# Score matmuls of a chunked linear attention as four 64x64 tiles of the array

## The chip, the cores and the metric

The kernel runs on one core of a Trainium2 chip. The metric is the device time of one execution in microseconds (us), taken as the median of three runs.

## The reference

Three stages follow one another. A linear attention with decay (4 batches, 8 heads, 768 positions, head size 48) makes 3072 rows of 384 numbers; a gated layer with eight experts sends each row with a positive skip score through one expert; a last layer of width 2048 follows for all rows. The change touches the attention alone, which is this recurrence:

```python
for t in range(S):
    kt, vt, rt = (k[:, :, t], v[:, :, t], r[:, :, t])
    cur = np.einsum('bhd,bhe->bhde', u[None] * kt, vt)
    y[:, :, t] = np.einsum('bhd,bhde->bhe', rt, state + cur)
    state = w[None, :, :, None] * state + np.einsum('bhd,bhe->bhde', kt, vt)
```

## The kernel before

The attention goes through each batch in 6 chunks of 128 positions, 24 chunks in all (`Fori` over batches, chunks unrolled inside). Inside a chunk a position sees the earlier ones through a 128x128 matrix of scores per head, and the earlier chunks through a carried state. Heads go in four pairs `q`. One head of a pair, `g` = 0, lies on partitions 0 to 47, the other, `g` = 1, on partitions 64 to 111; with padding a pair is 128 partitions. All operands are float32, and one float32 matmul leaves two matmul records in the trace, one for each of two passes, each with its own weight load; a transpose on TensorE leaves one.

TensorE (PE) does the following for chunk `c`, in program order. `scores` (L485 to 493): 8 matmuls, four pairs for `g` = 0 into the PSUM bank `ps_att[0]`, then four for `g` = 1 into `ps_att[1]`; the stationary operand is 48 rows by 128 keys of `kT`, the moving one 48 rows by 128 queries of `rT`. `turn` for the next chunk (L478): 8 transposes of the decayed `r_dec` and `k_dec`. `chunk_kv` (L501): the update of the state. `from_state` (L510): the part of the result that comes from the state (not in a batch's first chunk). `turn_x` of the chunk before (L534). `from_chunk` (L524): masked scores times values, into `ps_y`. `gate` of the chunk before (L541). A batch's last chunk has no `chunk_kv`, and the last chunk of all has no `turn` either.

VectorE (DVE) runs beside it. When `from_chunk` is through, it makes the chunk's rows `x_out` (L392), then, for the next chunk but one, `r_dec` (L327) and `k_dec` (L330), which `turn` waits for. Then it multiplies the scores by the causal mask into `att` (L363, one instruction for each `g`, each waiting for `att_done[g]`), which `from_chunk` waits for. ScalarE copies the transposed `rT` and `kT` out of PSUM (L428, L429), and the next `scores` waits for them. GpSimd multiplies `rk` and `rku` (L284, L287).

All five queues run in the order in which the code stands, with semaphores between them. Routing, experts and the last layer begin when the attention block has ended.

Of the kernel before, what the change touches and what calls it, by code (L numbers as in the profile page):

```python
# [28 lines left out]
P = 128  # L29


def build(nc, r, k, v, w, u, w_skip, w_gate, w1, w2, w_in, w_out, out):
    B, H, S, D = r.shape
    DM = H * D
    PAIRS = H // 2
    SLOT = 64
# [23 lines left out]
    with whole:  # L60
        scope = [whole]

        def sb(name, shape, dt=F32):
            return scope[0].enter_context(nc.sbuf_tensor(name, shape, dt))

        def psum(name, shape, dt=F32):
            return scope[0].enter_context(nc.psum_tensor(name, shape, dt))

        def sem(name):
            return whole.enter_context(nc.semaphore(name))  # L70
# [55 lines left out]
        rT = sb("rT", [P, 2, PAIRS * P])  # L126
        kT = sb("kT", [P, 2, PAIRS * P])
# [10 lines left out]
        ps_att = [psum(f"ps_att{h}", [P, PAIRS * P]) for h in range(2)]  # L138
# [15 lines left out]
        k_pow_ready = sem("k_pow_ready")  # L154
        pool_consts = sem("pool_consts")
        table_step = sem("table_step")

# [3 lines left out]
        def tile_sem(name):  # L163
            tile_sems[name] = sem(name)
            return tile_sems[name]
# [8 lines left out]
        att_done = [tile_sem(f"att_done{g}") for g in range(2)]  # L174
# [14 lines left out]
        def done(i):  # L189
            return i + 1 + LEAD  # L190
# [276 lines left out]
        def _(pe):  # L467
# [14 lines left out]
            def scores(b, c):  # L482
                i = b * NC + c
                pe.wait_ge(rT_ready, done(i))
                pe.wait_ge(kT_ready, done(i))  # L485
                for g in range(2):
                    pe.wait_ge(att_ready[g], done(i - 1))
                    rows = slice(g * SLOT, g * SLOT + D)
                    for q in range(PAIRS):
                        cols = slice(q * P, (q + 1) * P)  # L490
                        mm = nc.tensor.matmul(ps_att[g][:, cols], kT[rows, c % 2, cols], rT[rows, c % 2, cols],
                                              start=True, stop=True)
                    mm.then_inc(att_done[g], 1)

            def chunk_kv(b, c):
                n = c % RING
# [52 lines left out]
            with pe.Fori(0, B) as b:  # L549
                for c in range(NC):  # L550
                    scores(b, c)
                    if c + 1 < NC:
                        turn(b, c + 1)
                        chunk_kv(b, c)
                    else:
                        with pe.If(b < B - 1):
                            turn(b + 1, 0)
                    if c > 0:
                        from_state(b, c)
                        turn_x(b, c - 1)  # L560
                    else:
                        with pe.If(b > 0):
                            turn_x(b - 1, NC - 1)
                    from_chunk(b, c)
                    if c > 0:
                        gate(b, c - 1)
                    else:
                        with pe.If(b > 0):
                            gate(b - 1, NC - 1)
# [938 lines left out]
```

## Time and profile before

| what | value |
|---|---|
| median of 3 runs | 875.32 us (872.24 to 878.29) |
| span of the profiled execution | 864.3 us |
| PE busy in it | 778.2 us, 90% |
| DVE busy in it | 561.6 us, 65% |
| score matmuls in it (L491) | 384 records, 48.4 us, first start 23.0 us, last 230.7 us |
| share of the span by stage, roughly | attention to 238 us, routing to 276, experts to 426, last layer to the end |

Busy time of the PE counts a matmul from its start to a modelled end, so that neighbours overlap, and a stretch that reads as full may be one in which each matmul waits for its turn. The granted clock, PEclk, is a share of the full clock of 2.4 GHz; 0.50 is the lower level of 1.2 GHz. In the attention it is found at both.

### The profile page before, as it was taken

To read this page: it belongs to the slowest core of one execution; us is meant where nothing else is said; L and a number is where in the kernel's file an instruction comes from. 1 tells how busy PE (TensorE), PEld (TensorE's weight loads), DVE (VectorE), ACT (ScalarE), POOL (GpSimd) and SP (SyncE) were. 2 spreads that over 40 slices of the span, in tenths; PEclk is the share of its full clock that TensorE was granted. 3 is DMA by queue.
4 is the path that set the end of the run, shared out by engine and by line. 5 is a ranking of instruction groups with operands and counts; after the bars stand their busy time and mean duration, and the time that the engine had idled before them with its cause. 6 is when DMAs were issued, how large, how long until landed. Compare 5 with 4: busy or idle time off the path is not lost.

```text
span 864.3 us, 13013 instructions
## 1 busy us (share of the span) xinstructions
PE 778.2 (90%) x4652; PEld 723.5 (84%) x4652; DVE 561.6 (65%) x616; ACT 412.8 (48%) x473; POOL 138.3 (16%) x162
## 2 busy tenths in 40 slices
PE   1999899999924999999398999999999999999997
PEld 0999899999824999999377889888898889889986
DVE  7576665656584667676227856776677666775676
ACT  3222222222203554555056657756766567656771
POOL 4354434443211122212000000000000000000000
PEclk9998886968956999999698999999999999999999
DMA  6264644645116576757300101100000010000100
GB/s 125 62 147 98 136 108 99 143 97 129 44 31 225 187 250 199 248 185 245 93 14 1 36 1 37 37 0 36 18 18 28 8 36 0 36 0 1 38 1 36
DMA packets 117880, 69.87 MB, mean 81 GB/s; under 512 B 91113, under 2 KB 112890, under 8 KB 117856
## 3 DMA queue, kind: packets, MB, share of 16 engines
q1 hardware_dynamic: 110736, 58.40, 24.6%
q0 software_dynamic: 2304, 6.23, 2.0%
q10 hardware_dynamic: 4816, 4.93, 1.6%
q8 instruction: 14, 0.23, 0.1%
q14 instruction: 10, 0.08, 0.0%
HBM read 57.82 MB, written 12.58 MB: 81 GB/s over the span
## 4 chain that ended last, share of the span: by engine, by line
PE 44%; DVE 4%; ACT 2%; issue 1%; ACTq 0%; DVEq 0%
PE ps_h L1324 7%; PE ps_h L1326 7%; PE ps_h L1325 7%; PE ps_res L1340 7%; PE ps_res L1341 7%; PE ps_res L1342 7%; PE ps_h L1315 1%; ACT h L1398 1%; DVE n L1452 1%; DVE n L1450 1%; DVE g_lo L1456 1%; ACT e L1402 0%; DVE g_hi L1454 0%; DVE e L1463 0%; DVE n L1467 0%
## 5 line engine op out<-in xcount | busy, mean ns | idle before, releaser
L1340 PE MATMUL ps_res<-wout_hi,g_hi 128*128 128x384 f32 x352 | 120.8, 343 | 4.2 <-DVE g_lo L1442 4.2
L1341 PE MATMUL ps_res<-wout_lo,g_hi 128*128 128x384 f32 x352 | 120.2, 341 | 0.0
L1342 PE MATMUL ps_res<-wout_hi,g_lo 128*128 128x384 f32 x352 | 120.1, 341 | 0.0
L1398 ACT ACTIVATE h<-ps_h 128x512 f32<-128x512 f32 x96 | 56.7, 599 | 130.2 <-PE ps_h L1326 108.7
L1324 PE MATMUL ps_h<-x_hi,win_hi 128*128 128x512 f32 x288 | 114.8, 399 | 1.9 <-DVE x_lo L1428 1.4
L1326 PE MATMUL ps_h<-x_hi,win_lo 128*128 128x512 f32 x288 | 114.7, 398 | 0.0
L1325 PE MATMUL ps_h<-x_lo,win_hi 128*128 128x512 f32 x288 | 114.5, 398 | 0.0
L1463 DVE TENSOR_SCALAR e<-h 128x2048 f32<-128x2048 f32 x24 | 29.5, 1228 | 86.2 <-ACT h L1398 86.2
L1467 DVE SCALAR_TENSOR_TENSOR n<-e 128x2048 f32<-128x2048 f32 x24 | 55.0, 2293 | 45.6 <-ACT e L1402 45.6
L1340 PEld LDWEIGHTS ps_res<-wout_hi,g_hi 128*128 128x128 f32 x352 | 66.8, 190 | 5.3 <-DVE g_lo L1442 4.6
L428 ACT ACTIVATE rT<-ps_rT 128x512 f32<-128x512 f32 x24 | 14.3, 597 | 119.0 <-PE ps_kT L478 119.0
L1341 PEld LDWEIGHTS ps_res<-wout_lo,g_hi 128*128 128x128 f32 x352 | 66.9, 190 | 0.7
L1324 PEld LDWEIGHTS ps_h<-x_hi,win_hi 128*128 128x128 f32 x288 | 54.6, 190 | 15.0 <-DVE x_lo L1428 1.8
L1342 PEld LDWEIGHTS ps_res<-wout_hi,g_lo 128*128 128x128 f32 x352 | 66.8, 190 | 0.0
L1326 PEld LDWEIGHTS ps_h<-x_hi,win_lo 128*128 128x128 f32 x288 | 54.5, 189 | 13.2
L1325 PEld LDWEIGHTS ps_h<-x_lo,win_hi 128*128 128x128 f32 x288 | 54.7, 190 | 12.3
L1237 PE MATMUL ps_h<-xe_hi,w_hi 128*128 128x256 f32 x192 | 54.5, 284 | 3.7 <-issue 3.7
L1239 PE MATMUL ps_h<-xe_hi,w_lo 128*128 128x256 f32 x192 | 54.3, 283 | 0.0
L1238 PE MATMUL ps_h<-xe_lo,w_hi 128*128 128x256 f32 x192 | 54.3, 283 | 0.0
L1408 ACT ACTIVATE e<-n,two 128x2048 f32<-128x2048 f32 x24 | 48.3, 2011 | 8.7 <-DVE n L1467 8.4
L1435 DVE TENSOR_TENSOR n<-n,e 128x2048 f32<-128x2048 f32 x22 | 50.2, 2283 | 1.9 <-ACT e L1381 1.9
L1437 DVE TENSOR_TENSOR n<-n,h 128x2048 f32<-128x2048 f32 x22 | 50.4, 2292 | 0.8
(187 smaller groups left out, 1691.7 us busy)
## 6 DMA issues: line engine op xcount, KB each, us to landing
w_in<-in_moe_w SPq DMA_DIRECT2D x18, 1536.0 KB, 6.7
r_in<-in_r SPq DMA_DIRECT2D x24, 192.0 KB, 2.8
k_in<-in_k SPq DMA_DIRECT2D x24, 192.0 KB, 3.4
v_in<-in_v SPq DMA_DIRECT2D x24, 192.0 KB, 3.8
x_rows<-x_out ACTq DMA_DIRECT2D x24, 192.0 KB, 1.9
x<-x_rows SPq DMA_DIRECT2D x6, 768.0 KB, 4.5
out_rows<-res SPq DMA_DIRECT2D x24, 192.0 KB, 1.9
w_stage<-in_moe_w_in SPq DMA_DIRECT2D x24, 128.0 KB, 3.0
```

The costliest lines, as they stand in the source:

```text
L1237: nc.tensor.matmul(dst, w1_hi[:, j, cols], xe_hi[:, j, :], start=(j == 0), stop=False)
L1238: nc.tensor.matmul(dst, w1_hi[:, j, cols], xe_lo[:, j, :], start=False, stop=False)
L1239: mm = nc.tensor.matmul(dst, w1_lo[:, j, cols], xe_hi[:, j, :], start=False, stop=(j == KT - 1))
L1324: nc.tensor.matmul(ps_h2[f][:], win_hi[:, j, cols], x2_hi[:, j, :], start=(j == 0), stop=False)
L1325: nc.tensor.matmul(ps_h2[f][:], win_hi[:, j, cols], x2_lo[:, j, :], start=False, stop=False)
L1326: mm = nc.tensor.matmul(ps_h2[f][:], win_lo[:, j, cols], x2_hi[:, j, :], start=False, stop=(j == KT - 1))
L1340: nc.tensor.matmul(dst, g_hi[:, q % 2, f, toks], wout_hi[:, at, :], start=lead, stop=False)
L1341: nc.tensor.matmul(dst, g_hi[:, q % 2, f, toks], wout_lo[:, at, :], start=False, stop=False)
L1342: mm = nc.tensor.matmul(dst, g_lo[:, q % 2, f, toks], wout_hi[:, at, :], start=False, stop=end)
L1398: nc.scalar.activation(h2[:, q % 2, f, :], ps_h2[f][:], ACT.Copy).then_inc(h2_ready[f], 1)
L1437: nc.vector.tensor_tensor(n2[:, p], n2[:, p], h2[:, p], ALU.mult).then_inc(g_ready, 1)
L1467: nc.vector.scalar_tensor_tensor(n2[:, p], e2[:, p], 2.0, e2[:, p], ALU.add, ALU.mult).then_inc(n_ready, 1)
```

## The change

The 8 score matmuls of a chunk become 16. Each takes half of the keys, 64 columns of `kT`, as its stationary operand, and writes the partitions 0 to 63 or 64 to 127 of its bank. With 48 rows it then takes a tile of 64 by 64 of the array: rows by `g`, columns by `half`. The order is no longer all of `g` = 0 and then all of `g` = 1: for each pair of heads the instructions go over the four tiles. The wait for both `att_ready` stands ahead of all of them, on an instruction of its own that adds to a new semaphore, `pe_go`, which nobody reads. Both `att_done` come with the last two matmuls.

```diff
-                    rows = slice(g * SLOT, g * SLOT + D)
-                    for q in range(PAIRS):
-                        cols = slice(q * P, (q + 1) * P)
-                        mm = nc.tensor.matmul(ps_att[g][:, cols], kT[rows, c % 2, cols], rT[rows, c % 2, cols],
-                                              start=True, stop=True)
-                    mm.then_inc(att_done[g], 1)
+                pe.sem_inc(pe_go, 1)
+                HALF = P // 2
+                for q in range(PAIRS):
+                    cols = slice(q * P, (q + 1) * P)
+                    for half in range(2):
+                        keys = slice(q * P + half * HALF, q * P + (half + 1) * HALF)
+                        for g in range(2):
+                            rows = slice(g * SLOT, g * SLOT + D)
+                            mm = nc.tensor.matmul(ps_att[g][half * HALF:(half + 1) * HALF, cols],
+                                                  kT[rows, c % 2, keys], rT[rows, c % 2, cols], start=True, stop=True)
+                            if q == PAIRS - 1 and half == 1:
+                                mm.then_inc(att_done[g], 1)
```

On TensorE, in the second chunk of a batch, the order before is this; it goes from the gate of the chunk before over the scores to the transposes for the next chunk:

```order
L541 MATMUL ps_gate<-gate_w,xT 128x9 x3
L491 MATMUL ps_att0<-rT,kT 128x128 [waits att_ready0,kT_ready,rT_ready]
L491 MATMUL ps_att0<-rT,kT 128x128 x3
L491 MATMUL ps_att1<-rT,kT 128x128 [waits att_ready1]
L491 MATMUL ps_att1<-rT,kT 128x128 x3
L473 REGISTER_ALU
L478 MATMUL ps_rT<-ident,r_dec 128x128 [waits kT_ready,rT_ready,dec_ready]
```

The same place with the change, where the sixteen matmuls are drawn together in a row without their buffer numbers; two neighbours write `ps_att[0]` and `ps_att[1]` in turn:

```order
L548 MATMUL ps_gate<-gate_w,xT 128x9 x3
L497 MATMUL ps_att<-rT,kT 64x128 [waits att_ready1,att_ready0,rT_ready,kT_ready]
L497 MATMUL ps_att<-rT,kT 64x128 x15
L474 REGISTER_ALU
L479 MATMUL ps_rT<-ident,r_dec 128x128 [waits kT_ready,rT_ready,dec_ready]
```

What moved is the second `att_ready`, from the middle of the scores to their start; what stands ahead of the scores and behind them is as it was.

In a batch's last chunk TensorE has, with the change, a branch behind the scores, under which the next batch's first transposes stand; the last chunk of all goes over them to `from_state` (L517):

```order
L497 MATMUL ps_att<-rT,kT 64x128 [waits att_ready1,att_ready0,rT_ready,kT_ready]
L497 MATMUL ps_att<-rT,kT 64x128 x15
L563 COMPARE_AND_BRANCH
L474 ISA
L475 REGISTER_ALU [waits dec_ready]
L479 MATMUL ps_rT<-ident,r_dec 128x128 [waits kT_ready,rT_ready]
L479 MATMUL ps_rT<-ident,r_dec 128x128 x3
L479 MATMUL ps_kT<-ident,k_dec 128x128 x4
L563 UNCONDITIONAL_BRANCH
L513 REGISTER_ALU
L517 MATMUL ps_y<-state,rT 128x96 [waits x_ready,state_ready]
```

Nothing moved there beside the scores themselves.

## Rows read from the trace of the kernel before

**Rows 1.** The page: span of the profiled execution.

```profile
span 864.3 us, 13013 instructions
```

**Rows 2.** Waits on PE from 16 to 238 us: total us, times, longest.

```profile
PE ps_rT L478 <- DVE k_dec L330: 11.2, 17, 1.8
```

**Rows 3.** Timeline of one chunk: start, us, engine, line, what, xcount, [idle before].

```profile
120.05 1.71 PE L491 MATMUL ps_att<-rT,kT 48*128 48x128 f32 x16
120.84 1.34 DVE L330 TENSOR_TENSOR k_dec<-k_in,k_pow 128x384 f32<-128x384 f32 x1
122.43 1.00 PE L478 MATMUL ps_rT<-ident,r_dec 128*128 128x128 f32 x4 [0.67 <-DVE k_dec L330]
```

**Rows 4.** Timeline of PE, narrow windows: score records at full, then half clock.

```profile
120.05 0.48 PE L491 MATMUL ps_att<-rT,kT 48*128 48x128 f32 x2
120.05 0.71 PE L491 MATMUL ps_att<-rT,kT 48*128 48x128 f32 x4
120.38 0.72 PE L491 MATMUL ps_att<-rT,kT 48*128 48x128 f32 x7
...
139.72 0.79 PE L491 MATMUL ps_att<-rT,kT 48*128 48x128 f32 x2
139.72 1.22 PE L491 MATMUL ps_att<-rT,kT 48*128 48x128 f32 x4
```

**Rows 5.** Timeline: chunk without an idle PE, whole at half clock.

```profile
139.72 3.09 PE L491 MATMUL ps_att<-rT,kT 48*128 48x128 f32 x16
140.62 0.55 DVE L330 TENSOR_TENSOR k_dec<-k_in,k_pow 128x384 f32<-128x384 f32 x1
142.74 0.47 PE L478 MATMUL ps_rT<-ident,r_dec 128*128 128x128 f32 x1
```

**Rows 6.** The same of the chunk before it, a batch's first.

```profile
128.62 2.48 PE L491 MATMUL ps_att<-rT,kT 48*128 48x128 f32 x16
129.22 0.55 DVE L330 TENSOR_TENSOR k_dec<-k_in,k_pow 128x384 f32<-128x384 f32 x1
131.04 1.11 PE L478 MATMUL ps_rT<-ident,r_dec 128*128 128x128 f32 x4
```

**Rows 7.** The same of the second batch's first chunk.

```profile
76.90 2.00 PE L491 MATMUL ps_att<-rT,kT 48*128 48x128 f32 x16
77.54 0.55 DVE L330 TENSOR_TENSOR k_dec<-k_in,k_pow 128x384 f32<-128x384 f32 x1
78.83 1.11 PE L478 MATMUL ps_rT<-ident,r_dec 128*128 128x128 f32 x4
```

**Rows 8.** The first two chunks of all: `k_dec` and the transposes behind the scores.

```profile
23.79 1.08 DVE L330 TENSOR_TENSOR k_dec<-k_in,k_pow 128x384 f32<-128x384 f32 x1
25.98 0.47 PE L478 MATMUL ps_rT<-ident,r_dec 128*128 128x128 f32 x1
34.43 0.55 DVE L330 TENSOR_TENSOR k_dec<-k_in,k_pow 128x384 f32<-128x384 f32 x1
35.89 0.47 PE L478 MATMUL ps_rT<-ident,r_dec 128*128 128x128 f32 x1
```

**Rows 9.** Timeline: what follows the scores of the last chunk, with no idle time.

```profile
230.90 0.80 PE L510 MATMUL ps_y<-state,rT 128*128 128x96 f32 x5
```

**Rows 10.** Stretches: us, busy PE, PEld, DVE, ACT, POOL, PEclk, DMA share, GB/s.

```profile
78.17:81.58 3.41, 3.41 (x17) 3.19 (x17) 1.30 (x2) 1.26 (x4) 2.55 (x4) 0.50 0.91 209
81.58:88.41 6.83, 5.01 (x48) 4.80 (x47) 5.92 (x8) 1.52 (x4) 4.68 (x5) 1.00 0.49 103
129.37:146.43 17.06, 17.06 (x87) 16.59 (x85) 7.65 (x13) 4.00 (x9) 6.87 (x8) 0.50 0.53 122
76.90:128.62 51.72, 47.71 (x375) 46.44 (x374) 34.38 (x53) 13.23 (x30) 22.68 (x24) 0.87 0.53 122
128.62:183.23 54.61, 52.42 (x375) 51.11 (x374) 33.34 (x53) 13.23 (x30) 22.30 (x24) 0.78 0.50 115
```

**Rows 11.** Timeline of PE: the shortest idle time before the transposes.

```profile
159.89 0.33 PE L478 MATMUL ps_rT<-ident,r_dec 128*128 128x128 f32 x1 [0.48 <-DVE k_dec L330]
```

More of the change, by code:

```diff
@@ L156, in build @@
         table_step = sem("table_step")
+        pe_go = sem("pe_go")
         LEAD = RING
```

## The prediction, made before the run

> **What bounds the kernel now.** The page gives a span of 864.3 us [rows 1]; the median of the runs is 875.32 us, so 11.0 us lie around the span, and I keep them. The scores are issued from 23 to 231 us alone, in the attention, and routing begins when that block ends. So I ask what sets the end of each of the 24 chunks, and read in this order: who waited for whom, one chunk in order of time, then every place where the score matmuls are followed at once by other work of TensorE.
>
> The list of waits says that TensorE stood before the transposes 17 times, 11.2 us in all, for `k_dec` of VectorE [rows 2]. One of the 17 is the very first transposes, ahead of any scores. In the other 16 the scores were through before `k_dec` was. In such a chunk [rows 3] the scores run from 120.05 to 121.76, `k_dec` ends at 122.18, and the transposes start at 122.43, after 0.67 us of idle time. The shortest of these idle times is 0.48 us [rows 11]. There the chunk goes from `from_chunk` over `x_out`, `r_dec` and `k_dec` on VectorE to the transposes; gate and scores lie beside it.
>
> In seven chunks it is the other way round: the transposes start with no idle time behind the scores, and `k_dec` has long ended. These are the first two chunks of all [rows 8], the first of the second batch [rows 7], the first two of the third batch [rows 6, 5], and the first two of the fourth, which repeat those of the third to 0.02 us. In all of them the clock was at the lower level during the scores or part of them: 16 records take 3.09 us there [rows 5] and 1.71 at full clock [rows 3]. The last chunk has no transposes behind its scores, and goes on with no idle time [rows 9]. So the change can gain in eight chunks, and has at most its own idle time to lose in each of the other sixteen before it costs anything.
>
> **What a score stage costs now.** At full clock two records of one row group take 0.48 us from first start to end, four 0.71, a step of 0.115 us for each further one; at half clock 0.79 and 1.22, a step of 0.215 [rows 4]. Sixteen in one file would take 0.48 + 14 x 0.115 = 2.09 us, but they take 1.71 [rows 3]. So `g` = 1 already runs beside the end of `g` = 0: in the thick of it seven records lie within 0.72 us [rows 4], where one file would take 0.48 + 5 x 0.115 = 1.06. What the change can add is that both row groups start together, and that two column halves run beside each other.
>
> **What it costs after.** Each of four tiles gets four matmuls, eight records. A record streams the same 128 queries as before, so I leave its step as it was, although the weights are half as wide. If the four tiles run side by side the stage takes 0.48 + 6 x 0.115 = 1.17 us at full clock, 0.54 less, and 0.79 + 6 x 0.215 = 2.08 at half clock, 1.01 less. No row shows two column tiles, so I bound this. From above (the halves of a row group queue behind each other, the row groups still overlap): sixteen records in a file, 2.09 and 0.79 + 14 x 0.215 = 3.80 us, which is 0.38 and 0.71 more than now. From below I let the shorter weight load give nothing. I take the side by side value, since the one pair of tiles that rows show does overlap.
>
> Records double, to 32 a chunk. The densest stretch has seven starting within 0.72 - 0.27 = 0.45 us, 0.075 each [rows 4]; were that the issue limit and not the two files' own steps (two files at 0.115 give 0.058), 32 would take 31 x 0.075 + 0.27 = 2.6 us, 0.9 more than now at full clock. I take no limit, and keep that as a bound. The added instruction with its two waits costs nothing: `from_chunk` of the chunk before, earlier in TensorE's order, has already waited for both `att`. Behind it stand scores and transposes, and it is ready before them. `att_done` for `g` = 0 now comes with the last matmul, 1.17 us after the first; VectorE is in `k_dec` until 2.13 us after it [rows 3]. At half clock it comes after 2.08 us, about when VectorE begins the mask.
>
> **The sum, chunk by chunk.** The transposes cannot start sooner than 0.25 us after `k_dec` (122.18 to 122.43) [rows 3]; what a chunk gains is the smaller of the stage's gain and of the way down to that.
> - Sixteen chunks with idle time: nothing. The gain only makes the idle time longer, and TensorE is then late by VectorE's chain as now.
> - First chunk of all: `k_dec` ends at 24.87, so 25.12 instead of 25.98: 0.86. The second: 35.23 instead of 35.89: 0.66 [rows 8].
> - First of batch two: 78.34 instead of 78.83: 0.49 [rows 7].
> - First of batches three and four: of the eight records per tile about six start before the clock falls at 129.37 [rows 10], the others at 0.215; the stage ends after some 1.5 us instead of 2.48: 0.95 each, just under the 1.02 that `k_dec` leaves [rows 6].
> - Second of batches three and four: 1.01 each (`k_dec` leaves 1.32) [rows 5].
> - Last chunk: 0.54.
>
> Together 0.86 + 0.66 + 0.49 + 2 x 0.95 + 2 x 1.01 + 0.54 = 6.5 us, at an unchanged clock.
>
> The clock is the second term. In batch two it fell to 1.2 GHz at 78.17 with 0.73 us of scores left, then came transposes and `chunk_kv`, and it was back at 2.4 GHz at 81.58 [rows 7, 10]. In batch three it fell with 1.73 us of scores left, and stayed at 1.2 GHz from 129.37 to 146.43; batch four does the same. From first scores to next first scores batch two takes 51.72 us and batch three 54.61 [rows 10], 2.89 more. With the change some 0.75 us of scores would be left at 129.37, which is batch two's case. I take batch two's length for both, and then, as there, 0.49 for the first chunk. That makes 1.52 (batch one) + 0.49 + 2 x (2.89 + 0.49) + 0.54 = 9.3 us, and 875.3 - 9.3 = **866.0 us**.
>
> **The rivals.**
> *The column halves queue.* Sixteen records in a file for each row group. The sixteen idle times of 0.48 and more hide the 0.38 us; half clock costs 0.71 in four chunks, some 0.65 in three, and 0.38 in the last: 5 us, 880. For it speaks that no row shows column tiles overlap; against it, that TensorE takes up `g` = 1 while `g` = 0 still has records waiting [rows 4].
>
> *Each record's weight load is uncovered (slower).* The second record of a file comes 0.21 us after the first at full clock (0.48 - 0.27), against a step of 0.115 later: a load that nothing covers. If two halves of one row group could not load beside each other's matmul, all sixteen of a row group would step so: 15 x 0.21 + 0.27 = 3.4 us at full clock, 1.7 more than now and 1.1 beyond the idle time, in sixteen chunks 18; at half clock 15 x 0.37 + 0.42 = 6.0, 2.9 more in four chunks; about 2.2 in three, 1.7 in the last: some 38 us, 913. It decides from a step of about 0.135 us, where the idle times are used up and the other eight chunks cost 9 us. The Trainium skill, page "TensorE: Matmul & The Clock Gate", section "Part 3: Packing small matmuls — row/col tiling", says that a weight load overlaps a running matmul only if its row group is another one; taken by the letter this rival follows, and the sum would be 913 instead of 866. No run so far has two column tiles, and its table in the same section reports column tiles that gain.
>
> *The clock falls oftener (slower).* TensorE idles longer in sixteen chunks. A batch that goes batch three's way instead of two's costs 2.89 us; more than 1% needs four of them with nothing gained elsewhere. Against it: the work per chunk is the same.
>
> *No difference.* The issue limit of 0.075, or a chain that I take for hidden, eats the gain: 875, 872 to 878.
>
> **Chances.** Side by side as forecast, with the clock's help or without: 0.62. Halves queue 0.17, loads uncovered 0.05, clock 0.08, no difference 0.08. Since a measurement of this kernel tells no less than 1%, 8.75 us, from no change, the forecast's own spread is split: with the clock's term it is just over that, without it 6.5. If the clock also rises sooner in batch one, where both first chunks run at half, it gives about 2.9 more, and the short spells at half clock in the middle of the batches may shift too: down to 857. Above, the range goes to the queueing halves, 880. Faster by over 1%: 0.43 (two thirds of the forecast's chance); within 1%: 0.43; slower: 0.14.
>
> **What would show it.** Right: a score stage of about 1.2 us at full clock and 2.1 at half; idle times before the transposes of about 1.0 us in the warm chunks instead of 0.5; batches three and four at about 51 us. The halves queue if the stage takes 2.1 us at full clock; loads are uncovered if it takes over 3. Wrong by the clock, if the stages are as short as said and the batches are not; wrong by the path, if the transposes wait for something other than `k_dec`.

## The result and the profile after

The changed kernel takes 847.5 us (844.3 to 850.1), the kernel before beside it 873.9 us (872.2 to 878.3): a ratio of 0.9704, 95% interval 0.9645 to 0.9762. It is faster by 26 us where I had forecast 9, and it lies 9.5 us below the lower end of my range.

The page's first line for the changed kernel, and its view of the core (span, mean granted clock), with the same line of the kernel before in the second fence:

```profile
span 846.0 us, 13805 instructions
core 0: 846.0 us, clock 0.951
```

```profile
core 0: 864.3 us, clock 0.928
```

The two profiled spans differ by 18.3 us, not by 26. The profiled execution of the changed kernel was timed at 847.8 us, so 1.8 us lie around its span, not the 11 that I had taken for the kernel before. With 1.8 us the profiled execution of the kernel before took about 866 us, which is quick for it: in the series below it was run 33 times more, at 856.2 to 885.3 us, median 872.3.

The waits of the attention, of which the row in [rows 2] is the old one, and one chunk at full clock in order of time, which answers to [rows 3]. The last two lines, from narrow windows, only show where the next scores start:

```profile
PE ps_rT L479 <- DVE k_dec L331: 25.2, 20, 2.2
```

```profile
98.00 1.10 PE L497 MATMUL ps_att<-rT,kT 48*64 48x128 f32 x32
98.78 1.34 DVE L331 TENSOR_TENSOR k_dec<-k_in,k_pow 128x384 f32<-128x384 f32 x1
100.18 0.66 PE L479 MATMUL ps_rT<-ident,r_dec 128*128 128x128 f32 x4 [1.08 <-DVE k_dec L331]
...
105.65 0.56 PE L497 MATMUL ps_att<-rT,kT 48*64 48x128 f32 x12
114.95 0.56 PE L497 MATMUL ps_att<-rT,kT 48*64 48x128 f32 x12
```

The 32 score records take 1.10 us instead of 1.71, the transposes start 0.06 us after the end of `k_dec`, and TensorE stands idle for 1.08 us where it stood for 0.5 to 0.7 in most chunks. It now waits for `k_dec` 20 times for 25.2 us, instead of 17 times for 11.2. From these scores to the next ones (105.65) it is 7.65 us; the next chunk, to 114.95, takes 9.30, because the clock falls in it. The kernel before also took 7.65 us for a chunk at full clock, from the start below to the 120.05 of [rows 3]:

```profile
112.40 0.37 PE L491 MATMUL ps_att<-rT,kT 48*128 48x128 f32 x1
```

The stretches of the changed kernel, with PEclk third from the end, show that fall, two others, and a stretch between falls; then the four batches:

```profile
60.47:63.89 3.42, 3.42 (x19) 3.42 (x17) 1.22 (x3) 1.08 (x2) 0.33 (x1) 0.50 0.92 228
84.37:87.78 3.41, 3.41 (x18) 3.41 (x18) 0.84 (x2) 1.08 (x2) 0.00 (x0) 0.50 0.38 116
87.78:108.26 20.48, 17.14 (x222) 16.36 (x221) 16.19 (x25) 5.47 (x13) 11.26 (x12) 1.00 0.54 120
108.26:111.67 3.41, 3.41 (x19) 3.41 (x18) 1.24 (x3) 1.08 (x2) 0.39 (x1) 0.50 0.76 200
```

```profile
22.97:74.03 51.06, 46.08 (x462) 44.24 (x462) 33.29 (x53) 12.45 (x29) 23.40 (x24) 0.93 0.48 110
74.03:121.88 47.85, 40.89 (x472) 39.34 (x471) 34.04 (x53) 13.24 (x30) 23.16 (x24) 0.93 0.57 132
121.88:169.70 47.82, 40.88 (x471) 39.33 (x470) 34.11 (x53) 13.23 (x30) 23.18 (x24) 0.93 0.57 132
169.70:217.50 47.80, 41.39 (x472) 39.57 (x471) 32.40 (x51) 12.64 (x29) 20.81 (x22) 0.93 0.41 100
```

The second and third batch take 47.85 and 47.82 us at a PEclk of 0.93, where [rows 10] had 51.72 at 0.87 and 54.61 at 0.78. The two stretches of 17 us at 1.2 GHz, at the start of batches three and four, are gone. Of the short falls, of 3.4 us each, batch two has two where it had four; over the attention, from the first clock record on, there are eight where there were nine. The last chunk's scores start at 210.61 us instead of 229.26, so the whole profiled difference of 18 us arose in the attention. The clock records begin only at 40.6 us before and 36.6 us after the change, at full clock; the mean clock, and the 0.93 of the first batch, count the time ahead of them as full too.

### The profile page after: what moved, and what is told of

Same layout as the page of the kernel before. It is cut to its first block, busy times and chain, and to the rows that moved or that the text cites. A ratio compares the mean times of both kernels' runs of the same rounds, so it can differ in the third digit from the quotient of the medians.

```text
span 846.0 us, 13805 instructions
## 1 busy us (share of the span) xinstructions
PE 744.3 (88%) x5036; PEld 688.8 (81%) x5036; DVE 562.6 (66%) x616; ACT 412.8 (49%) x473; POOL 140.5 (17%) x162
## 4 chain that ended last, share of the span: by engine, by line
PE 45%; DVE 4%; ACT 2%; issue 1%; ACTq 0%; DVEq 0%
PE ps_h L1333 7%; PE ps_h L1331 7%; PE ps_h L1332 7%; PE ps_res L1347 7%; PE ps_res L1348 7%; PE ps_res L1349 7%; PE ps_h L1322 1%; ACT h L1405 1%; DVE n L1459 1%; DVE n L1457 1%; DVE g_lo L1463 1%; ACT e L1409 0%; DVE g_hi L1461 0%; DVE e L1470 0%; DVE n L1474 0%
## 5 line engine op out<-in xcount | busy, mean ns | idle before, releaser
L1182 ACT ACTIVATE h_hi<-ps_h 128x512 fp32r<-128x512 f32 x32 | 19.2, 600 | 65.7 <-PE ps_h L1246 63.8
```

## The experiments

The theories. **A**: what counts is that both row groups start together; the key halves add nothing. **B**: the column tiles carry the gain. And for the clock, which by the split further down gave most of it: **C**, busy work in TensorE's idle time holds the clock up, against others that stand with the runs. All were run beside the kernel before, in three series in which it had medians of 872.3 (e1 to e4), 871.2 (e5 to e7) and 874.5 us (e8, e9); times are medians of all executions, since that kernel scatters.

| kernel | us (range) | mean granted clock, median |
|---|---|---|
| before (33 executions in these series) | 872.3 (856.2 to 885.3) | 0.917 |
| changed | 847.5 (844.3 to 850.1) | 0.950 |
| e1 row groups in turn, no halves | 848.5 (847.7 to 848.9) | 0.943 |
| e2 halves in the old order | 902.9 (901.8 to 903.4) | 0.872 |
| e3 changed, 4 fill matmuls | 838.6 (835.8 to 838.7) | 0.966 |
| e4 before, 2 fill matmuls | 866.6 (858.3 to 870.2) | 0.929 |
| e5 before, 4 fill matmuls | 866.4 (863.4 to 872.4) | 0.941 |
| e6 e1, 4 fill matmuls | 838.7 (838.0 to 843.4) | 0.965 |
| e7 changed, 2 fill matmuls | 837.2 (835.8 to 840.9) | 0.960 |
| e8 e1, scores later | 865.2 (860.9 to 870.0) | 0.927 |
| e9 e1, scores twice | 842.6 (840.7 to 843.7) | 0.962 |

**e1: the rotation without the halves.**

```diff
+                pe.sem_inc(pe_go, 1)
+                for q in range(PAIRS):
+                    cols = slice(q * P, (q + 1) * P)
+                    for g in range(2):
+                        rows = slice(g * SLOT, g * SLOT + D)
+                        mm = nc.tensor.matmul(ps_att[g][:, cols], kT[rows, c % 2, cols], rT[rows, c % 2, cols],
+                                              start=True, stop=True)
...
```

> The key halves are left away: 8 score matmuls a chunk as before, each over all 128 keys, but going over the two row groups in turn (pair by pair, g = 0 then g = 1), with both waits ahead. Theory A (what counts is that both row groups start together; the halves add nothing): each row group still has eight records, so the stage takes about 1.11 us at full clock, as the changed kernel's does, and the time is the changed kernel's 847.5, within 4. Theory B (the column halves carry the gain, by their overlap or by keeping the clock up): the stage is no shorter than 1.4 us, or it is and the clock falls as often as before; the time is over 858.

It took 848.5 us, 1.0 above the changed kernel. One chunk of it in order of time, and its second batch:

```profile
97.49 1.16 PE L494 MATMUL ps_att<-rT,kT 48*128 48x128 f32 x16
99.68 0.55 PE L479 MATMUL ps_rT<-ident,r_dec 128*128 128x128 f32 x3 [1.02 <-DVE k_dec L331]
```

```profile
73.52:121.36 47.84, 41.24 (x375) 40.00 (x375) 34.06 (x53) 13.23 (x30) 23.15 (x24) 0.93 0.57 132
```

The sixteen records take 1.16 us, and the batch 47.84, as in the changed kernel to 0.01 us. Theory A stands: a row group had eight records before, and a tile has eight after. But for 0.06 us, all that the change does to the stage is to let the second row group start with the first, and a new order of the old matmuls does that too. The wait for the second `att_ready` moved ahead in e1 as well, and no run moves it alone; `from_chunk` has waited for both by then.

**e2: the halves without the rotation.** Eight matmuls of `g` = 0 over its two column tiles, then `g` = 1, each group behind its own wait on an instruction of its own.

```diff
                 for g in range(2):
                     pe.wait_ge(att_ready[g], done(i - 1))
+                    pe.sem_inc(pe_go, 1)
...
+                        for half in range(2):
+                            keys = slice(q * P + half * HALF, q * P + (half + 1) * HALF)
...
```

> The key halves without the rotation over row groups: 16 score matmuls a chunk, all eight of g = 0 first (its two column tiles in turn), then all of g = 1, each group behind its own wait. Theory A: the halves of g = 0 run beside each other, but g = 1 is taken up late again, when only a few records of g = 0 still wait; the stage takes 1.5 to 1.8 us at full clock, and the time is near the kernel before, 866 to 876. Theory B: column tiles alone give most of the gain, stage 1.2 us or less, time under 855.

The stage is near the old one, as theory A had it, but the time is not: 902.9 us, 30 more than before. Its scores wholly at half clock and in a chunk in which the clock falls, then four stretches and its third batch:

```profile
85.26 2.89 PE L496 MATMUL ps_att<-rT,kT 48*64 48x128 f32 x32
115.22 2.33 PE L496 MATMUL ps_att<-rT,kT 48*64 48x128 f32 x32
```

```profile
105.67:112.49 6.82, 6.82 (x49) 6.49 (x44) 3.29 (x5) 1.08 (x2) 2.32 (x2) 0.50 0.66 153
112.49:115.91 3.42, 3.42 (x42) 3.40 (x44) 2.57 (x5) 1.10 (x3) 1.66 (x3) 1.00 0.00 1
115.91:122.73 6.82, 6.82 (x49) 6.49 (x43) 3.20 (x5) 1.09 (x2) 2.23 (x2) 0.50 0.66 153
122.73:126.15 3.42, 3.42 (x42) 3.40 (x44) 2.75 (x5) 1.10 (x3) 1.66 (x3) 1.00 0.01 1
```

```profile
146.71:208.16 61.45, 61.03 (x472) 58.81 (x471) 33.56 (x53) 13.23 (x30) 22.92 (x24) 0.64 0.44 102
```

At half clock the scores take 2.89 us, where the kernel before takes 3.09 [rows 5] and the changed one 1.98; no chunk has them wholly at full clock, so the 1.5 to 1.8 us that theory A expects there was not measured. Each row group has sixteen records, and one file of sixteen would need 3.80 us at half clock, so the two column tiles of one row group do run beside each other. But the clock falls in the middle of the scores of nearly every chunk, and 6.82 of each 10.24 us are at 1.2 GHz. The PEclk of the batch is 0.64, and it takes 61.45 us. So 64-column tiles do not hold the clock up, and the changed kernel's work in another order takes 55 us more.

**e3 and e4: busy work in the idle time.** The fill is a product of the identity with itself into PSUM columns that nobody reads, behind the scores: four matmuls in the changed kernel, two in the kernel before.

```diff
+            def fill(n):
+                for _ in range(n):
+                    nc.tensor.matmul(ps_xT[:, DM:512], ident[:], ident[:], start=True, stop=True)
...
                     scores(b, c)
+                    fill(4)
```

> The changed kernel with four matmuls of the identity by itself behind each chunk's scores, written to PSUM columns that nobody reads: 8 records, about 0.9 us at full clock, into the idle time of 1.09 us ahead of the transposes. Theory C (the clock falls because of that idle time; each fall costs a chunk 1.65 us, 9.30 instead of 7.66): the falls in the middle of the batches go, and with 8 of them the time is about 834. Theory D (the clock depends on something else): the falls stay, and the time is 847 to 853, since only the chunks without idle time get longer.

> The kernel before with two such matmuls behind each chunk's scores, 0.45 us into its idle time of about 0.5 us. Theory C (what the change saved is mostly time at the lower clock, and busy work in the idle time would have saved it too): under 862 without any change to the scores. Theory D (the shorter score stage itself is what keeps the clock up): 872 to 880, and the long spells at 1.2 GHz at the start of the third and fourth batch stay.

A chunk of e3, in which the fill ends where the transposes start, and its second batch; then the second and third batch of e4:

```profile
47.75 1.10 PE L497 MATMUL ps_att<-rT,kT 48*64 48x128 f32 x32
48.79 1.16 PE L554 MATMUL ps_xT<-ident 128*128 128x128 f32 x8
49.95 0.66 PE L479 MATMUL ps_rT<-ident,r_dec 128*128 128x128 f32 x4
```

```profile
70.01:115.72 45.71, 43.92 (x520) 41.85 (x519) 34.44 (x53) 13.22 (x30) 22.86 (x24) 1.00 0.60 138
```

```profile
74.15:123.20 49.05, 49.02 (x399) 47.74 (x398) 34.27 (x53) 13.23 (x30) 22.66 (x24) 0.90 0.56 128
123.20:179.65 56.45, 55.24 (x399) 53.79 (x399) 34.34 (x53) 13.23 (x30) 22.66 (x24) 0.79 0.49 111
```

In e3 PEclk is 1.00 through the batch, which takes 45.71 instead of 47.85 us, and the kernel takes 838.6: 8.9 faster than the changed one for work that nobody needs. Theory C holds there; I had said 834, without the little that the fill itself puts on the path. In e4 it does not hold. The kernel before had almost no idle time left with two fills, and its third batch was still at 0.79; 866.6 us lies between the two numbers expected. Its range, and that of e5 below, lie within the range of the kernel before, so the 5 us or so that fill gains there by the medians are not clear of that kernel's scatter.

**e5, e6 and e7: more fill before, the rotation alone with fill, less fill after.** The same edit with four matmuls in the kernel before (e5), four in e1 (e6), two in the changed kernel (e7).

> The kernel before with four matmuls of the identity behind each chunk's scores, 0.9 us at full clock, about 0.4 us more than its idle time there. Theory C (the length of a batch goes by its time at 1.2 GHz, and enough busy work holds the clock up, with staggered scores too): PEclk 1.00 through the attention, and the time is e3's 838.6 plus some 0.4 us in each of 24 chunks, about 849, although the scores are as slow as before. Theory E (the staggered score stage itself lets the clock fall, whatever stands behind it): falls as in e4, 862 to 885.

> Row groups in turn without the key halves (as in e1), with four matmuls of the identity behind each chunk's scores (as in e3). Theory A (the halves add nothing): e3's 838.6, within 3, and the clock stays up. Theory B (the 64-column tiles help to hold the clock): falls come back, 845 or more.

> The changed kernel with two matmuls of the identity behind each chunk's scores: 0.45 us, which leaves 0.6 us of idle time in place of 1.09, about what the kernel before has. Theory C with the idle time as the only cause: the kernel before falls oftener with that idle time, so the falls stay, 845 to 850. Theory C with the work of the whole stretch between one chunk's from_chunk and the next transposes as the cause: fewer falls than the changed kernel's two in a batch, 838 to 845.

A chunk of e5 at full clock, then a batch of it with falls and a stretch without; then the second batch of e6 and of e7:

```profile
76.52 1.71 PE L491 MATMUL ps_att<-rT,kT 48*128 48x128 f32 x16
78.16 1.16 PE L547 MATMUL ps_xT<-ident 128*128 128x128 f32 x8
79.16 0.60 PE L478 MATMUL ps_rT<-ident,r_dec 128*128 128x128 f32 x4
```

```profile
128.12:182.06 53.94, 53.19 (x423) 51.94 (x422) 34.29 (x53) 13.22 (x30) 22.65 (x24) 0.87 0.51 117
182.06:214.30 32.24, 31.49 (x285) 30.75 (x284) 23.68 (x37) 9.47 (x22) 15.95 (x18) 1.00 0.56 130
```

```profile
71.09:116.81 45.72, 44.15 (x423) 42.50 (x422) 34.42 (x53) 13.24 (x30) 22.83 (x24) 1.00 0.59 138
```

```profile
70.80:115.38 44.58, 41.24 (x495) 39.16 (x494) 33.76 (x53) 13.24 (x30) 23.18 (x24) 1.00 0.62 141
```

e5 went as theory E said: 866.4 us. In the stretch at 1.00, the first four chunks of batch four, the third and the fourth take 8.05 and 8.04 us (from 198.23 over 206.28 to 214.32), 0.4 more than 7.65, as the fill's excess would have it; but elsewhere the clock falls, with no idle time between scores and transposes. e6 is e3 again without the halves (838.7; 45.72 us a batch): theory A once more. e7 shows that 0.45 us of fill is enough to hold the clock at 1.00 in the second and third batch; in the fourth it falls once, at 176.91 us. Such a batch takes 44.58 us, 1.13 less than e3's, all of it in the first two chunks of the batch (85.39 - 70.80 instead of 85.74 - 70.01). At 837.2 us it is the fastest kernel of the study, with e3 and e6, whose ranges overlap its own, and faster than both given kernels. It also rules out that the idle time alone decides: TensorE is idle for 51.72 - 47.71 = 4.0 us of the kernel before's second batch [rows 10] and for 3.3 us of e7's, and by the same difference for 0.4 us in e2's third batch, where PEclk is lowest.

**e8: the same dense scores, later.** In a batch's first five chunks the scores of e1 wait for `r_dec`, so that the idle time lies ahead of them.

```diff
...
                 pe.sem_inc(pe_go, 1)
+                if c + 1 < NC:
+                    pe.wait_ge(r_dec_ready, done(i + 1))
+                    pe.sem_inc(pe_go, 1)
...
```

> Row groups in turn without halves (as e1), but in a batch's first five chunks the scores wait for r_dec, so that the 1.1 us of dense scores stand some 0.9 us later and the idle time lies ahead of them instead of behind; the transposes, which wait for k_dec, should not move at full clock. Theory F (what counts for the clock is that the same scores are issued densely): the time is e1's 848.5, within 5, and the clock falls about twice in a batch. Theory G (what counts is where the idle time lies against gate and transposes, not the density): falls become oftener or long spells come back, 858 or more.

A chunk of it at full clock, and its second batch:

```profile
51.81 1.16 PE L499 MATMUL ps_att<-rT,kT 48*128 48x128 f32 x16 [0.94 <-DVE r_dec L329]
52.99 0.84 PE L481 MATMUL ps_rT<-ident,r_dec 128*128 128x128 f32 x4
```

```profile
77.18:128.99 51.81, 44.63 (x374) 43.11 (x375) 34.65 (x53) 13.23 (x30) 22.64 (x24) 0.87 0.53 121
```

865.2 us, so theory G: the stage is as dense as in e1, the idle time 0.94 us instead of 1.02, and yet the batch is at 0.87 and 51.81 us, the kernel before's 51.72. Part of the 17 us over e1 is direct: where the clock is low, late scores end after `k_dec`. But density alone is not what holds the clock.

**e9: the dense scores twice.** Each chunk's matmuls are issued a second time into the same place.

```diff
-                for q in range(PAIRS):
+                for m in range(2 * PAIRS):
+                    q = m % PAIRS
...
```

> Row groups in turn without halves (as e1), with each chunk's 8 score matmuls issued twice over into the same place: a dense stage of about 1.95 us at full clock, which fills the idle time ahead of the transposes with scores, not with full-array matmuls. Theory H (scores on 48 rows in two row groups hold the clock as other work does): the falls go, as with the identity matmuls of e6, and the time is 836 to 843. Theory I (scores hold it little; what the change saved came from making their stretch short): falls as often as in the kernel before, which has 1.71 us of scores there, and 860 to 880.

A chunk and the second batch:

```profile
95.86 2.06 PE L495 MATMUL ps_att<-rT,kT 48*128 48x128 f32 x32
98.05 0.66 PE L479 MATMUL ps_rT<-ident,r_dec 128*128 128x128 f32 x4
```

```profile
72.39:118.09 45.70, 43.25 (x471) 42.09 (x470) 34.59 (x53) 13.23 (x30) 22.85 (x24) 1.00 0.60 138
```

842.6 us, with PEclk 1.00 in this batch, theory H: more scores hold the clock as the fill does. A kernel with twice the score work, in a longer stage than the kernel before has, is 30 us faster than it.

## Why the prediction was wrong, point by point

**What bounds the kernel: right.** Sixteen chunks were to gain nothing, with an idle time grown to about 1.0 us. It is 1.08 in the chunk shown, and that chunk takes 7.65 us from scores to scores, as such a chunk did before; TensorE waits for `k_dec`, as before.

**The stage: right, and a little long.** 1.17 us at full clock forecast, 1.10 measured, as eight records per tile and not sixteen. At half clock 2.08 forecast, and in the first two chunks, which lie ahead of the first clock record, with the transposes behind them:

```profile
23.14 1.98 PE L497 MATMUL ps_att<-rT,kT 48*64 48x128 f32 x32 [1.47 <-ACT kT L430]
25.06 1.11 PE L479 MATMUL ps_rT<-ident,r_dec 128*128 128x128 f32 x4
...
31.94 1.99 PE L497 MATMUL ps_att<-rT,kT 48*64 48x128 f32 x32
34.10 1.12 PE L479 MATMUL ps_rT<-ident,r_dec 128*128 128x128 f32 x4 [0.17 <-DVE k_dec L331]
```

1.98 and 1.99 us, 1.8 times the 1.10, as 3.09 is to 1.71 in [rows 5] and [rows 3]. The narrow windows at full clock show all four tiles at once:

```profile
98.00 0.34 PE L497 MATMUL ps_att<-rT,kT 48*64 48x128 f32 x4
98.00 0.45 PE L497 MATMUL ps_att<-rT,kT 48*64 48x128 f32 x8
```

The first four end after 0.34 us and eight after 0.45, so four more cost 0.11, the step that one file had. The halves do not queue, and their loads are covered: two rivals fall. With the second goes the Trainium skill's sentence that a load overlaps only a matmul of another row group ("TensorE: Matmul & The Clock Gate", "Part 3: Packing small matmuls — row/col tiling"): here, and in e2 within one row group (2.89 us, where one file needs 3.80), column tiles overlap, and the measurement decides. What I did not see is that the halves are idle in this: I set side by side tiles against the present file, and did not ask which of the two tilings the eight records per file need. By the same rows the rotation over row groups alone gives 1.17 us (e1: 1.16).

**The direct sum, 6.5 us: about right, as far as it can be told.** Over the 33 executions of the kernel before, the time goes with the mean granted clock of the execution, 5.5 us for each 0.01, with a scatter of 1.9 us about the straight line. At the changed kernel's 0.9495 that line has 854.2 us; it takes 847.5, 6.7 less. This is a split by a fitted line, not a run, and the others scatter widely about it: e1, e3, e6, e7, e8 and e9 lie 9.2, 6.8, 7.0, 11.1, 1.6 and 4.7 below, e2, e4 and e5 lie 5.9, 1.1 and 7.6 above. One term was read wrongly: the transposes start 0.06 us after `k_dec` in most chunks, not 0.25, which I had taken from a batch's last chunk. That adds 0.5 us to the sum.

**The clock's term, 2.8 us beyond the direct sum: mis-sized, and the step that failed.** By the same line, and so with its uncertainty, from 0.917 to 0.950 is 18 us. I had let the long stretches at 1.2 GHz in batches three and four go, and taken for the rest that batch two's falls stay. They did not: it went from 51.72 us to 47.85, with two falls instead of four, and the third from 54.61 to 47.82. A fall costs its chunk 9.30 - 7.65 = 1.65 us, so each one that goes away is worth more than most of the terms that I added up. I had this in view, as "the short spells at half clock in the middle of the batches may shift too", but put nothing for it into the sum and some 6 us at most into the range.

**The base of the sum: wrong.** I set the span of one execution against the median and put the 11 us down to work around the span. 1.8 us lie around it; the other 9 were a profiled execution with a mean clock of 0.928 where the median one has 0.917. By its mean clock it spent less time at 1.2 GHz than most executions, which have no rows to show, and so there was less to gain in it.

**The rival that the clock falls oftener** was wrong for this change, but e2 and e8 show that its mechanism was real: another order of the same work took 55 us more than the changed kernel and 17 more than e1, of which 43 and 9 go with the clock by the fitted line. My argument against it, that the work per chunk is the same, is no argument.

**What stays open.** Why the clock holds better with the changed order. It is not the column tiles (e1, e2), not the density of the scores alone (e8), not the idle time alone (e7, e2). With fill or doubled scores behind dense scores the clock seldom falls from 40 us to the last chunk's scores: not at all in e6 and e9, once in e3's last chunk (201.37) and once in e7 (176.91). With staggered scores it falls in spite of fill (e4, e5). In the changed kernel the falls begin 23.9 us apart from 60.47 on, half a batch, and so lie in the second and the fifth chunk of each later batch, soon after a wait for `k_dec`; for the falls at 84.37 and 108.26 shown above:

```profile
83.16 0.66 PE L479 MATMUL ps_rT<-ident,r_dec 128*128 128x128 f32 x4 [2.20 <-DVE k_dec L331]
107.84 0.76 PE L479 MATMUL ps_rT<-ident,r_dec 128*128 128x128 f32 x4 [1.09 <-DVE k_dec L331]
```

But the wait of 1.08 us at 100.18, shown first, has no fall behind it. What sets a fall off, no run here separates.

## What to carry to other kernels

Before splitting matmuls into more tiles, count the records that each row group has to stream: where two row groups are issued one after the other, alternating their instructions gave the whole overlap here, and splitting into more tiles, which doubled the records, gave nothing more. Where the granted clock varies, read the mean clock and time of several executions before costing anything from one trace, and put a price on each fall. A short idle time of TensorE off the critical path may be worth filling, but measure it, since where the work stands matters as much as how much there is.

## What the runs showed of the hardware that I had not expected

- The second row group was taken up late in the kernel before not for want of issue: with 32 records to four tiles the stage is 1.10 us, 0.034 us a record, where I kept 0.075 as a possible limit.
- The granted clock of one and the same kernel scattered from 0.891 to 0.941, and its time with it from 885 to 856 us. The changed kernel's four executions lie within 5.8 us, but the four of the kernel before beside them lie within 6.1, so a smaller scatter is not shown.
- The kernel with the lowest median (e7, 837.2 us) does 48 fill matmuls that nobody reads.
